# Moving the layer-norm transposes around the h product and the state delta in even tiles

### Which function is being tuned?

```python
for t in range(S):
    cur = einsum('bhd,bhe->bhde', u[None] * kt, vt)
    y[:, :, t] = einsum('bhd,bhde->bhe', rt, state + cur)
    state = wt[:, :, :, None] * state + einsum('bhd,bhe->bhde', kt, vt)
x = y as (B*S, 384)
h = x @ w_in                                  # 384 -> 1024
e = exp(h - max(h)); sm = e / (sum(e) + 1e-9)
solu = h * sm
ln = (solu - mean(solu)) / sqrt(var(solu) + 1e-6) * g_ln
x2 = ln @ w_out                               # 1024 -> 384
out = (sigmoid(x2 @ w_gate) * (x2 @ w_val)) @ w_out2   # 384 -> 1536 -> 384
```

### Which lines change?

`h_first(n, b)` holds for even tiles from 4 to 22. In such a step TensorE issues h ahead of the first layer-norm transposes, and the second ones between delta and the transposes of y. ScalarE makes the second high part after the exponential instead of before it. VectorE, which is one step behind, makes the first low part after the maximum of h and the second one after `make_solu`, ahead of the state's update.

```diff
+    def h_first(n, b):
+        return b % 2 == 0 and not (isinstance(n, int) and not B <= n < TILES)
...
# scalar step
                     lnt_hi_part(n, b, c, 0)
-                    lnt_hi_part(n, b, c, 1)
+                    if not h_first(n, b):
+                        lnt_hi_part(n, b, c, 1)
                 if live(n, 1):
...
                     nc.scalar.activation(solus[(b - 1) % 2], h_ps[:, :], ACT.Exp, bias=neg_max[:, :],
                                          accum_out=exp_sum[:, :]).then_inc(exp_done, 1)
+                if h_first(n, b):
+                    lnt_hi_part(n, b, c, 1)
                 if live(n, 0):
                     x_hi_part(n)
...
# vector step
-                if live(m, 3):
+                ln_late = h_first(m - 1, (b - 1) % B)
+                if live(m, 3) and not ln_late:
                     lnt_lo_part(m, b, 0)
                 if live(m, 0):
                     decay_products(m, b)
...
                 if live(m, 2):
                     find_max(m)
                 if live(m, 3):
-                    lnt_lo_part(m, b, 1)
+                    lnt_lo_part(m, b, 0 if ln_late else 1)
...
                 if live(m, 2):
                     make_solu(m, b)
+                if ln_late:
+                    lnt_lo_part(m, b, 1)
                 if live(m, 1) and not first:
...
# tensor step
-                if live(n, 2):
+                if live(n, 2) and not h_first(n, b):
                     transpose_ln_first(n, b, c)
                 if live(n, 1):
                     w_in_product(n)
-                if live(n, 2):
+                if h_first(n, b):
+                    transpose_ln_first(n, b, c)
+                elif live(n, 2):
                     transpose_ln_second(n, b)
                 if live(n, 0):
                     y_product(n, b)
                     if not state_ends(n):
                         state_delta(n, b)
+                    if h_first(n, b):
+                        transpose_ln_second(n, b)
...
                     transpose_y(n)
```

### Where does the old version spend its time?

How to read it: one execution, slowest core, us unless ns; L and a number is a source line. 1 busy time by engine, 2 the same in 40 slices (tenths; PEclk the granted TensorE clock), 3 DMA queues, 4 the chain that set the end, 5 groups by cost and what they waited for, 6 DMA issues and landing times.

```text
span 843.5 us, 12783 instructions
## 1 busy us (share of the span) xinstructions
PE 818.1 (97%) x4966; PEld 734.9 (87%) x4966; DVE 410.2 (49%) x629; ACT 248.2 (29%) x465; POOL 183.9 (22%) x202
## 2 busy tenths in 40 slices
PE   7789999999999999999999999999999999999998
PEld 6669989899998998988988888888888888888887
DVE  6877787787787778734232213223122222322222
ACT  2423333334343333334222212222121222212212
POOL 4755445364453545410000000000000000000000
PEclk9779999999999999999999999999999999999999
DMA  9622423424243252330110101011010101001001
GB/s 250 174 69 79 143 81 103 124 76 136 86 112 109 78 150 72 116 131 7 57 38 1 38 0 38 1 38 37 1 37 0 37 0 37 0 0 38 1 1 37
DMA packets 34241, 53.49 MB, mean 63 GB/s; under 512 B 3456, under 2 KB 26112, under 8 KB 34208
## 3 DMA queue, kind: packets, MB, share of 16 engines
q1 hardware_dynamic: 34208, 53.04, 21.3%
HBM read 43.59 MB, written 9.44 MB: 63 GB/s over the span
## 4 chain that ended last, share of the span: by engine, by line
PE 72%; issue 9%; POOL 8%; DMA 5%; DVE 4%; SPq 1%; ACT 0%; POOLq 0%; DVEq 0%; ACTq 0%
PE out_ps L859 6%; PE out_ps L857 6%; PE gate_ps L858 6%; PE gate_ps L859 6%; PE out_ps L858 6%; PE gate_ps L857 6%; PE val_ps L857 6%; PE val_ps L859 6%; PE val_ps L858 6%; DMA rk_sb<-in_rkw 4%; PE h_ps L857 2%; PE h_ps L858 2%; PE h_ps L859 2%; PE y_ps L939 2%; PE lnt_ps L864 2%
## 5 line engine op out<-in xcount | busy, mean ns | idle before, releaser
L815 DVE TENSOR_TENSOR prod<-gate,val_ps 128x512 f32<-128x512 f32 x71 | 48.8, 688 | 258.4 <-ACT gate L600 258.4
L600 ACT ACTIVATE gate<-gate_ps 128x512 f32<-128x512 f32 x71 | 42.4, 597 | 278.0 <-PE val_ps L859 277.9
L859 PE MATMUL out_ps<-wo_hi,prod_lo 128*128 128x384 f32 x288 | 97.1, 337 | 0.0
L857 PE MATMUL out_ps<-wo_hi,prod_hi 128*128 128x384 f32 x288 | 97.0, 337 | 0.0
L858 PE MATMUL out_ps<-wo_lo,prod_hi 128*128 128x384 f32 x288 | 96.7, 336 | 0.0
L859 PE MATMUL gate_ps<-y_hi,gv_lo 128*128 128x512 f32 (+1 forms) x219 | 86.0, 393 | 0.0
L858 PE MATMUL gate_ps<-y_lo,gv_hi 128*128 128x512 f32 (+1 forms) x219 | 85.8, 392 | 0.0
L857 PE MATMUL val_ps<-y_hi,gv_hi 128*128 128x512 f32 (+1 forms) x219 | 84.7, 387 | 0.0
L859 PE MATMUL val_ps<-y_hi,gv_lo 128*128 128x512 f32 (+1 forms) x219 | 84.6, 386 | 0.0
L857 PE MATMUL gate_ps<-y_hi,gv_hi 128*128 128x512 f32 (+1 forms) x219 | 84.6, 386 | 0.0
L858 PE MATMUL val_ps<-y_lo,gv_hi 128*128 128x512 f32 (+1 forms) x219 | 84.6, 386 | 0.0
(11 more groups left out here) (109 smaller groups left out, 1691.3 us busy)
## 6 DMA issues: line engine op xcount, KB each, us to landing
vrk_sb<-in_vrk SPq DMA_DIRECT2D x24, 576.0 KB, 5.5
rk_sb<-in_rkw SPq DMA_DIRECT2D x48, 192.0 KB, 3.5
wq_sb<-in_rkw SPq DMA_DIRECT2D x48, 96.0 KB, 2.3
y_scratch<-yt_sb SPq DMA_DIRECT2D x36, 128.0 KB, 4.0
y_raw<-y_scratch SPq DMA_DIRECT2D x6, 768.0 KB, 4.4
gv_raw<-in_w_gate_val SPq DMA_DIRECT2D x20, 192.0 KB, 5.4
out<-out_sb SPq DMA_DIRECT2D x5, 768.0 KB, 3.5
wo_raw<-in_w_out SPq DMA_DIRECT2D x1, 2304.0 KB, 10.1
```

What stands on the lines that cost most here:

```text
L600: nc.scalar.activation(gate[:, i, :], gate_ps[i][:, :], ACT.Sigmoid).then_inc(gate_ready, 1)
L815: nc.vector.tensor_tensor(prod[:, i, :], gate[:, i, :], val_ps[i][:, :], ALU.mult).then_inc(prod_ready, 1)
L857: nc.tensor.matmul(out_ap, hi, w_hi, start=first, stop=False)
L859: return nc.tensor.matmul(out_ap, lo, w_hi, start=False, stop=last)
```

### How long did it take before?

| | |
|---|---|
| time, median of 3 | 844.48 us (842.91 to 844.77) |
| the profiled execution | 845.23 us, span 843.5 us |
| TensorE matmul busy | 818.1 us, 97% of the span |
| weight load, VectorE, ScalarE, GpSimd busy | 87%, 49%, 29%, 22% |
| 100 to 300 us: TensorE, VectorE busy | 197.6 us, 157.1 us |
| granted TensorE clock, 30 to 100, 100 to 300, 300 to 360 us | 0.90, 1.00, 0.97 |

### What was predicted before the run?

The prediction took TensorE, busy 97% of the span, to bound the kernel. About 0.4 us from the loop's odd steps and 0.9 us from tiles 20 and 22 made 1.3 us, giving 843.2 us, range 841.5 to 844.9.

### What happened to the run time?

The edit hardly moved the run time (-0.31%).

The kernel after took 842.70 us (median of 22 executions, 841.08 to 844.98) against 845.29 us for the kernel before in the same comparison (22 executions, 842.91 to 848.20). The ratio is 0.9969, with a 95% interval of 0.9960 to 0.9979: 0.31% faster, about 2.6 us.

A forecast was written before the change was run, and what follows sets the result against it.

The forecast's parts named there:

- can only shorten waits: Whole kernel: the change removes no instruction, so it acts only by shortening TensorE's waits, 2.4 us from 100 to 300 us.
- Tiles 20 and 22: Transposes of y wait 0.65 us for VectorE's sum; the second layer-norm transposes fill 0.43 us of each: 0.9 us.
- The failed step: Loop's odd steps: the normalisation begins 0.05 to 0.08 us earlier, about 0.4 us over nine odd steps.
- The way to the other side: Odd steps: extra ScalarE and VectorE work starts the normalisation 0.2 us later, nine times: 845.5 us; chance of slower 0.10.
- the 0.43 us: Even loop steps: with h issued before the four transposes, h, y and the chain to the normalisation end 0.43 us earlier.
- The clock: Transposes of y at 353.23 us, granted clock 0.97: if the shorter wait avoids the lower clock, another 1 to 1.5 us goes.
- The likeliest outcome: Whole kernel: time within 0.2% of the kernel before, chance 0.52; faster by over 0.2% had 0.38.

### Why was the prediction right in direction and half the size?

The measured 2.6 us has two causes. The larger is in the loop, 1.28 us of the two traces: VectorE's normalisation, on which TensorE's transposes wait, starts 0.08 us earlier in its step, and GpSimd's bonus multiply (it makes the bonus part of y), which had started 0.07 us ahead of it, starts 0.08 to 0.16 us later. In three odd tiles of eight that was enough for VectorE to get clear of the multiply, so that the normalisation took 0.81 instead of 1.31 us. With the new order in the loop alone the kernel took 0.9986 of the time before. The other cause is in tiles 20 and 22, where the second transposes fill a wait of TensorE, 0.8 us: with the new order in those tiles alone the kernel took 0.9988 of the time before. The two make 2.1 us; the other 0.5 us lie within the interval (1.8 to 3.4 us), and a part may be the clock. That the blocking, not the order, sets the loop's wait is shown by the kernel before with nothing but the multiply delayed behind the normalisation: all eight odd steps went from 16.73 to 16.25 us, and the kernel took 0.9943 of its time.

Point by point:

- That TensorE bounds the kernel and that the change acts through its waits was right: the even steps of the loop stayed at 13.28 to 13.29 us, and the odd ones changed where the transposes wait for the normalisation. That it "can only shorten waits" was not: in five odd steps the wait grew from 0.34 or 0.35 to 0.42 or 0.43 us.
- Tiles 20 and 22 were put at 0.9 us. Their waits went from 0.65 to 0.2 us and the steps, where the clock was the same, from 12.92 to 12.51 or 12.52 us: 0.8 us.
- The failed step is that the normalisation "begins 0.05 to 0.08 us earlier. Over nine odd steps that is about 0.4 us." (Nine times 0.05 to 0.08 us is 0.45 to 0.72 us, and only eight odd steps start their normalisation earlier: in tiles 21 and 23 of the kernel after it starts 0.60 us after the scores, as in the loop before.) The start was right: 0.51 to 0.53 instead of 0.60 us after the scores. The length was taken as fixed at 1.31 us. In fact 0.5 us of it was a block behind the multiply. Three steps lost the block and became 0.56 us shorter; five became 0.09 us longer, because the multiply still won, and now later in VectorE's instruction (1.47 us). The sum, 3 x 0.56 less 5 x 0.09 and small change, is the 1.28 us that the two traces show, where 0.4 was forecast.
- A clue stood in the trace before: the last two normalisations, with no multiply beside them, took 0.81 us and all those of the loop 1.31 us. The prediction used the 1.31 us of a single row as the duration. The last two, in the kernel before:

```profile
371.59 0.81 DVE L673 TENSOR_SCALAR work<-work,stats 128x1024 f32<-128x1024 f32 x1 [1.94 <-POOL stats L485]
...
385.87 0.81 DVE L673 TENSOR_SCALAR work<-work,stats 128x1024 f32<-128x1024 f32 x1 [2.41 <-POOL stats L485]
```

- The way to the other side, that the extra work on ScalarE and VectorE would start the normalisation 0.2 us later, did not come. The part of the chain that goes through ScalarE kept 0.40 of the 0.43 us: GpSimd's inverse root of the variance, which follows it, starts 0.39 us before the scores instead of 0.01 us after. VectorE's low part, ahead of its reduction, put the reduction's end from 0.34 to 0.53 or 0.55 us after the scores, and this set the start, 0.08 us earlier. That five odd steps still grew by 0.09 us has another reason, the block.
- The clock was named as open and stays partly so. In the profiled execution before, step 22 lasted 14.44 us with a granted clock down to 0.50 (the level of 1.2 GHz) for about 3 us of it, 1.52 us more than step 20's 12.92, and 0.87 us of this came back, as the next step had no wait for the normalisation. With the old order in tiles 20 to 22 three profiled executions had one, two and no such step; with the new order four had none. That fits a lower clock that follows the longer wait, but seven executions don't show it: waits of the same 0.65 us in tiles 21 and 23 of those last four were followed by no such step, and one of the executions with the old order had four such waits and no lower clock behind any. And with tiles 20 and 22 alone the measured gain, 0.12%, is hardly more than the 0.8 us of their waits.

The time, 842.7 us, lies in the range, 0.5 us below the forecast. That it came so near owes something to luck: the kernel before was at 845.29 us in the comparison and not at the 844.48 us from which the forecast was counted. Against its own comparison the gain was 2.6 us where 1.3 was forecast. The likeliest outcome, within 0.2%, did not come.

### What carries over to other kernels?

Compare the duration of one instruction in all its places before using it in a sum: where the same shape takes 0.81 us alone and 1.31 us beside an instruction of GpSimd, the difference can be a wait that no wait view shows; delaying the other instruction tests it. Where VectorE's instruction lies on the critical path and GpSimd's does not, a semaphore that holds GpSimd's back can be worth more than a reordering: here one line gave 0.57%, and the reordering 0.31%. A change that moves a start by less than 0.1 us can decide who goes first, so its effect is not read from the 0.1 us. Here both engines needed a result of each, and the engine whose own result came last went first.

### What did the runs show of the hardware that was not expected?

- A lead of 0.10 us in recorded starts was not enough for VectorE to hold its normalisation free of the multiply (1.47 us); 0.15 us was, in tile 2 of the kernel before, and so was 0.18 us (0.81 us, the multiply then 1.32 us instead of 0.83).
- A blocked instruction was cheaper than a waiting one: it ended 0.54 or 0.55 us after the multiply, against 0.11 and 0.81 us with a semaphore, as if a part of its fixed time had passed while it was blocked; no run tests this reading.
- Which odd tiles won (7, 11 and 15) was the same in two kernels; GpSimd's multiply started 0.08 us later there than in the others. The kernel has one difference that fits: a turn of the loop covers four tiles, and in these three tiles, and in no other of the eight, the multiply is the first instruction of GpSimd's next turn. With the normalisation held back behind the multiply, the multiply again started later in just these tiles, 0.69 us after the scores instead of 0.61 or 0.62; held back behind the normalisation instead, it started 0.09 us sooner in them. That the jump between two turns costs the 0.08 us was not tested.
- GpSimd's inverse root on 128x1 took 0.86 or 0.87 us in all eight odd steps of the loop after, and 0.55 or 0.56 us in those before. In the step of tile 7, after, it starts 0.09 us behind a product of VectorE with two inputs in SBUF (117.52 and 117.43 us). No run tests whether that is the cause.
